# Layer 1 of a fused convolution and two-layer FFN: integer rounding of the phase, no Abs, and another place for g and its rounding

**Trace summary.** The page is one execution under the profiler, slowest core; times in us unless marked ns, Lnnn a source line. Parts: engine busy times, 40 slices in busy tenths (PEclk is TensorE's granted clock), DMA queues, the critical chain, the costliest instruction groups (busy, mean ns, idle before and its releaser), DMA issues.

```text
span 2425.9 us, 31338 instructions
## 1 busy us (share of the span) xinstructions
PE 2385.2 (98%) x10624; PEld 1960.3 (81%) x10624; DVE 1587.9 (65%) x1872; ACT 1619.6 (67%) x1970; POOL 1347.9 (56%) x589
## 2 busy tenths in 40 slices
PE   4999999999999999999999999999999999999998
PEld 3888888888888888878788888888888888888887
DVE  7888888888888888888864444444444444444443
ACT  5887888788888878878765555555555555555554
POOL 2555555555555555656665555555555555555554
PEclk9999999999999999999999999999999999999999
DMA  3010000000000000111110110110110100101100
GB/s 87 16 31 31 15 30 24 22 30 15 30 30 15 30 24 30 40 33 33 61 35 27 33 39 26 32 39 26 32 39 26 32 28 30 39 26 32 39 14 13
DMA packets 84607, 75.07 MB, mean 31 GB/s; under 512 B 26193, under 2 KB 63057, under 8 KB 84561
## 3 DMA queue, kind: packets, MB, share of 16 engines
q1 hardware_dynamic: 84561, 74.48, 10.0%
HBM read 45.10 MB, written 29.36 MB: 31 GB/s over the span
## 4 chain that ended last, share of the span: by engine, by line
PE 90%; POOL 4%; issue 3%; DVE 2%; ACT 2%; DMA 0%; SPq 0%; DVEq 0%; POOLq 0%; ACTq 0%
PE acc_a L273 27%; PE acc_b L279 18%; PE slot L254 9%; PE slot L255 9%; PE slot L257 9%; PE slot L256 9%; PE slot L258 9%; POOL g_lo L388 3%; PE slot L456 1%; PE slot L837 1%; DVE mixed L606 1%; ACT phase L550 0%; DVE g L662 0%; ACT phase L541 0%; DMA g<-in_moe_w_out 0%
## 5 line engine op out<-in xcount | busy, mean ns | idle before, releaser
L388 POOL TENSOR_TENSOR g_lo<-g,g_hi 128x1024 fp32r<-128x1024 f32 x512 | 1249.9, 2441 | 1048.5 <-DVE g_hi L376 876.8
L902 DVE SCALAR_TENSOR_TENSOR g<-phase,slot 128x1024 f32<-128x1024 f32 x256 | 312.6, 1221 | 613.9 <-ACT phase L873 595.8
L871 ACT ACTIVATE phase<-slot 128x1024 f32<-128x1024 f32 x256 | 263.4, 1029 | 495.7 <-PE slot L258 495.7
L662 DVE TENSOR_TENSOR g<-phase,slot 128x1024 f32<-128x1024 f32 x256 | 311.6, 1217 | 165.9 <-ACT phase L558 165.9
L254 PE MATMUL slot<-xa_hi,in_a_hi 128*128 128x512 f32 x1024 | 403.2, 394 | 12.3 <-DVE g L662 4.9
L541 ACT ACTIVATE phase<-slot 128x1024 f32<-128x1024 f32 x256 | 263.4, 1029 | 225.5 <-PE slot L258 224.6
L255 PE MATMUL slot<-xa_lo,in_a_hi 128*128 128x512 f32 x1024 | 399.6, 390 | 0.0
L256 PE MATMUL slot<-xa_hi,in_a_lo 128*128 128x512 f32 x1024 | 399.5, 390 | 0.0
L257 PE MATMUL slot<-xb,in_b_hi 128*128 128x512 f32 x1024 | 399.5, 390 | 0.0
L258 PE MATMUL slot<-xb,in_b_lo 128*128 128x512 f32 x1024 | 399.1, 390 | 0.0
L651 DVE SCALAR_TENSOR_TENSOR phase<-phase,slot 128x1024 f32<-128x1024 f32 x256 | 310.2, 1212 | 24.5 <-ACT phase L541 24.5
(11 more groups left out here) (81 smaller groups left out, 2427.3 us busy)
## 6 DMA issues: line engine op xcount, KB each, us to landing
x_raw<-mid SPq DMA_DIRECT2D x64, 256.0 KB, 2.8
out<-out_t SPq DMA_DIRECT2D x32, 384.0 KB, 2.6
x_raw<-in_x SPq DMA_DIRECT2D x32, 256.0 KB, 2.8
mid<-y_a SPq DMA_DIRECT2D x32, 256.0 KB, 2.1
mid<-y_b SPq DMA_DIRECT2D x32, 256.0 KB, 2.2
x_t<-mid SPq DMA_DIRECT2D x64, 128.0 KB, 3.2
x_raw<-in_x SPq DMA_DIRECT2D x64, 64.0 KB, 2.5
stage<-in_moe_w_out SPq DMA_DIRECT2D x4, 512.0 KB, 4.2
```

The lines of the kernel that those rows point to most:

```text
L388: pool.tensor_tensor(g_lo[:, c % G_BUFS, :], g[:, c % 2, :], g_hi[:, c % G_BUFS, :].bitcast(F32), ALU.subtract).then_inc(s.g_lo_ready, 1)
L662: dve.tensor_tensor(g[:, c % 2, :], phase[:, n, :], slots[n][:], ALU.mult).then_inc(s1.g_ready, 1)
L902: dve.scalar_tensor_tensor(g[:, (c + LEAD) % 2, :], phase[:, n, :], 1.0, slots[n][:], ALU.subtract, ALU.max).then_inc(s2.g_ready, 1)
```

**Timings so far.**

- time, median of 3 runs: 2430.64 us
- the profiled execution: its time, its span: 2427.7 us, 2425.9 us
- granted TensorE clock, mean: 0.998
- TensorE busy: 2385.2 us (98%)
- VectorE busy: 1587.9 us (65%)
- ScalarE busy: 1619.6 us (67%)
- GpSimd busy: 1347.9 us (56%)
- chain that ended last: TensorE, GpSimd, issue, VectorE, ScalarE: 90%, 4%, 3%, 2%, 2%

**Task.**

```python
def _attn_ref(x, weight):            # x (4, 4096, 192), weight (8, 7): a causal 7-tap convolution
    w = softmax(weight)              # per head, over the taps
...
    out = np.einsum('hk,bskhg->bshg', w, x_unf)

def _moe_ref(x, w_in, w_out):        # 16384 tokens, 192 -> 2048 -> 192
    h = x @ w_in
    g = h * np.cos(h)
    return (g @ w_out).astype(np.float32)

def _moe2_ref(x, w_in, w_out):       # the same sizes
    h = x @ w_in
    g = np.where(h > 0.0, h, 1.0 * (np.exp(np.minimum(h, 0.0)) - 1.0))
    return (g @ w_out).astype(np.float32)

x = _attn_ref(x, weight); x = _moe_ref(x, ...); return _moe2_ref(x, ...)
```

**Modification.** The rounding on ScalarE adds a quarter and writes an integer instead of adding a large constant to a float; VectorE subtracts the quarter and h from that integer, so that the sine of the result needs neither the Abs nor a bias, and both go. All eight roundings of g to g_hi in a tile are done by ScalarE (before: two of eight). The sine of pair c+3 follows in the same step as its rounding. The multiplication to g stands in the step of its own pair in steps 1 to 3, and a step later, behind the subtraction of the next pair, in steps 5 to 8, where most taps of the convolution stand; step 1 has two multiplications, step 4 none. The late order in two steps is gone on all engines, the taps are spread over steps 4 to 8, and the accumulators are copied out at the end of step 7, in which they are finished, instead of at the start of step 8.

```diff
--- before.py
+++ after.py
@@ -22,6 +22,7 @@
 
 F32 = mybir.dt.float32
 F32R = mybir.dt.float32r
+I32 = mybir.dt.int32
 ALU = mybir.AluOpType
 ACT = mybir.ActivationFunctionType
 AX_X = mybir.AxisListType.X
@@ -29,7 +30,7 @@
 P = 128
 TOK = 512
 TWO_PI = 2.0 * math.pi
-ROUND = 1.5 * 2.0**23
+QUARTER = 0.25
 LEAD = 3
 G_BUFS = 4
 
@@ -62,7 +63,6 @@
         self.h_ready = sem(f"h_ready{n}")
         self.inner = sem(f"inner{n}")
         self.reduced = sem(f"reduced{n}")
-        self.folded = sem(f"folded{n}")
         self.func = sem(f"func{n}")
         self.g_ready = sem(f"g_ready{n}")
         self.g_hi_dve = sem(f"g_hi_dve{n}")
@@ -138,7 +138,7 @@
         acc_b = ps("acc_b", [P, TOK])
 
 
-        s1 = Signals(sem, 1, hi_on_act=(6, 7))
+        s1 = Signals(sem, 1, hi_on_act=tuple(range(PAIRS)))
         s2 = Signals(sem, 2, hi_on_act=(), earlier=s1)
         ident_zero, ident_ready = sem("ident_zero"), sem("ident_ready")
         taps_loaded, taps_step, taps_exp = sem("taps_loaded"), sem("taps_step"), sem("taps_exp")
@@ -188,7 +188,6 @@
 
         stages = [phase[:, 2, :], phase[:, 0, :], phase[:, 1, :], g[:, 0, :], g[:, 1, :], stage[:]]
         STAGE_ONLY = 5
-        G_PIECES = 5
         stage_of = [0, 1, 2, 3, 4] + [STAGE_ONLY] * (2 * PIECES - STAGE_ONLY)
 
         def stage_view(m):
@@ -433,14 +432,15 @@
         slot1, before1 = slot_plan(LEAD + 1)
         slot2, before2 = slot_plan(LEAD, 1)
         assert slot2[0] == (slot1[PAIRS - 1] + 1) % 3
-        mix_steps = {3: 3, 4: 3, 5: 2, 6: 2, 7: 3, 8: 1}
+        mix_steps = {4: 4, 5: 3, 6: 2, 7: 3, 8: 2}
         assert sum(mix_steps.values()) == MIX
+        BEHIND = (5, 6, 7, 8)
+
+        def g_behind(c):
+
+            return c >= 1 and body(c)[1] in BEHIND
+
         EARLY_MIX = -(-MIX // (LEAD + 1))
-
-        def is_late(c):
-
-
-            return c >= 1 and (c + LEAD) % PAIRS in (LEAD + 2, LEAD + 3)
 
         def turn_input(pe, i, t):
 
@@ -468,13 +468,11 @@
                     pe.wait_ge(x_taken, 2 * TAKES)
                 if c == 0:
                     pe.wait_ge(w_lo, EARLY_PIECES)
-                if is_late(c):
-                    second_product(pe, s1, layers[0], i, c)
                 if pair_exists(i, c + LEAD):
                     t = (c + LEAD) // PAIRS
                     first_product(pe, s1, layers[0], slot1, before1, i, c + LEAD, x_taken,
                                   tiles(i, t + 3, TAKES) if tile_exists(i, t + 2) else None)
-                if c >= 0 and pair_exists(i, c) and not is_late(c):
+                if c >= 0 and pair_exists(i, c):
                     second_product(pe, s1, layers[0], i, c)
                 t, k = body(c)
                 if c >= 1 and k == 1 and tile_exists(i, t + 2):
@@ -538,42 +536,32 @@
                     return
                 n = slot1[c % PAIRS]
                 act.wait_ge(s1.h_ready, pairs(i, c + 1))
-                act.activation(phase[:, n, :], slots[n][:],
-                               ACT.Identity, bias=ROUND).then_inc(s1.inner, 1)
-
-            def fold(i, c):
+                act.activation(phase[:, n, :].bitcast(I32), slots[n][:],
+                               ACT.Identity, bias=QUARTER).then_inc(s1.inner, 1)
+
+            def cosine(i, c):
 
                 if not pair_exists(i, c):
                     return
                 n = slot1[c % PAIRS]
                 act.wait_ge(s1.reduced, pairs(i, c + 1))
-                act.activation(phase[:, n, :], phase[:, n, :], ACT.Abs).then_inc(s1.folded, 1)
-
-            def cosine(i, c):
-
-                if not pair_exists(i, c):
-                    return
-                n = slot1[c % PAIRS]
-                act.wait_ge(s1.folded, pairs(i, c + 1))
-                act.activation(phase[:, n, :], phase[:, n, :], ACT.Sin,
-                               bias=math.pi / 2, scale=-TWO_PI).then_inc(s1.func, 1)
+                act.activation(phase[:, n, :], phase[:, n, :], ACT.Sin, scale=-TWO_PI).then_inc(s1.func, 1)
 
             def step(i, c):
                 t, k = body(c)
                 if c == 2 - LEAD:
                     act.wait_ge(w_lo, EARLY_PIECES)
-                if c >= 1 and k == PAIRS:
+                round_turns(i, c + LEAD)
+                if not g_behind(c):
+                    g_hi_on_act(act, s1, i, c + 2)
+                cosine(i, c + LEAD)
+                if c >= 1 and k == PAIRS - 1:
                     take_output(act, i, t)
-                if not is_late(c):
-                    round_turns(i, c + LEAD)
-                fold(i, c + 2)
-                g_hi_on_act(act, s1, i, c + 1)
-                cosine(i, c + 2)
-                if is_late(c):
-                    round_turns(i, c + LEAD)
+                if g_behind(c):
+                    g_hi_on_act(act, s1, i, c + 2)
                 if c < 0:
                     hi_of_weights(EARLY_PIECES + c + LEAD)
-                if c >= 1 and k == PAIRS - 1 and piece_at(i, t, 0) is not None:
+                if c >= 1 and k == 5 and piece_at(i, t, 0) is not None:
                     hi_of_weights(piece_at(i, t, 0))
                 if c >= 1 and k == 1 and tile_exists(i, t + 1):
                     act.wait_ge(mix_step, tiles(i, t + 2, MIX))
@@ -648,7 +636,7 @@
                     return
                 dve.wait_ge(s1.inner, pairs(i, c + 1))
                 n = slot1[c % PAIRS]
-                dve.scalar_tensor_tensor(phase[:, n, :], phase[:, n, :], ROUND, slots[n][:],
+                dve.scalar_tensor_tensor(phase[:, n, :], phase[:, n, :].bitcast(I32), QUARTER, slots[n][:],
                                          ALU.subtract, ALU.subtract).then_inc(s1.reduced, 1)
 
             def activation(i, c):
@@ -663,23 +651,23 @@
 
             def step(i, c):
                 t, k = body(c)
-                if c == 1 - LEAD:
-                    dve.wait_ge(w_lo, G_PIECES)
+                if c < 2 - LEAD:
+                    dve.wait_ge(w_lo, EARLY_PIECES + c + LEAD)
                 mixes = []
                 if c >= 1 and tile_exists(i, t + 2):
                     first = sum(n for at, n in mix_steps.items() if at < k)
                     mixes = list(range(first, first + mix_steps.get(k, 0)))
-                if not is_late(c):
-                    reduce_turns(i, c + LEAD)
-                activation(i, c + 2)
-                if is_late(c):
-                    reduce_turns(i, c + LEAD)
-                if c >= 1 and k == 2 and tile_exists(i, t + 1):
+                if c >= 1 and k == 1:
+                    activation(i, c + 2)
+                reduce_turns(i, c + LEAD)
+                if g_behind(c):
+                    activation(i, c + 2)
+                elif c < 0 or 1 <= k <= 3:
+                    activation(i, c + LEAD)
+                if c >= 1 and k == 3 and tile_exists(i, t + 1):
                     lo_part_b1(dve, i, t + 1)
                 for m in mixes:
                     mix(dve, i, t + 2, m)
-                if pair_exists(i, c + 2):
-                    g_hi_on_dve(dve, s1, i, c + 2)
                 if c < 0:
                     lo_of_weights(EARLY_PIECES + c + LEAD)
                 if c < 1:
```

**Forecast.** TensorE was taken to bound layer 1, busy 997.25 of 1000 us. About half of some 16 us of its pace, plus a little at the start, gave 2430.6 - 9 = 2421.6, say 2422 us; range 2410 to 2435.

**Effect.** The edit hardly moved the run time (+0.42%).

The kernel after the change takes 2439.63 us (median; 2438.59 to 2441.69), before 2429.95 us: ratio 1.0042, 95% interval 1.0031 to 1.0053. So it is slower, by 0.4%, where 2422 us were forecast, and lies above the forecast range of 2410 to 2435 us. (The 8591.15 us among the runs of before lies far off all others and enters no comparison.)

What follows compares the result with a forecast made beforehand.

Steps and rivals of the forecast that it cites:

- about 750 and 730 of 1000 us: Layer 1: ScalarE gives 225.0 us and takes 169, falling to about 750; VectorE loses 112, to about 730; neither becomes the limit.
- the new chain fits into the steps: First product to g_lo: shorter by an Abs and a hand-over, longer by 0.35 us; about three steps of 4.53 us suffice.
- about half of a possible 16 us: TensorE in layer 1: layer 2's matmul pace (0.2226 us against 0.2257) would save some 16 us; about half was expected.
- a little was to be gained: At the start: a little gain on top of about half of the 16 us, with no separate size given.
- busy neighbours: TensorE in layer 1: beyond 2.4 us of waits on g_lo, a slightly slower pace, possibly caused by the busy other engines.
- The strongest way to the other side: Accumulators read in the step that fills them: TensorE waits 1.05 us in each of 32 tiles, about 2464 us; no separate chance.
- What the prediction assumed without a row: Rounding on ScalarE and subtraction on VectorE: the integer form should cost the same per element.

**Why the prediction was wrong.**

**What it got right.** It forecast that ScalarE and VectorE would fall to about 750 and 730 of 1000 us without this being worth anything by itself, that the new chain fits into the steps, and that about half of a possible 16 us would come back to TensorE: 2421.6 us. ScalarE and VectorE came to 753 and 743 us, and the waits for g_lo went. With the start of VectorE's loop moved by four instructions, and the work and its order as in the change, the kernel took 2420.8 us (before: 2430.31 us). So the sign was right for the work; that the size agrees within 1 us is in part luck. In the trace of that run the 23 tiles of the loop gain 8.2 us and now take 36.95 us each, the 36.96 us of a tile of layer 2, so that there all of the pace comes back and not half; the last tiles gain 2.3 us more; and the start, where a little was to be gained, loses 3.3 us (7.2 us in all between the two profiled executions, 9.5 between the medians).

**The step that failed, and the main cause.** The prediction added up engine time and waits and put the jump back to the start of VectorE's loop at nothing, without a word. In the trace of the kernel before it is nearly free (0.23 us from the branch to the next instruction). After the change five such jumps cost 20.2 us. The change removes 48 of the 307 instructions of VectorE's loop and 5 of those ahead of it, and so moves the loop. At its new place instruction packets come in every pass (21 of 8192 bytes in 210 to 960 us, none before), and at the jump back VectorE's sequencer stands 3.6 us, runs two instructions, and stands 2.4 us more. The multiplication to g that it has to do next then comes 3.5 us late, and TensorE, whose next product needs the slot that this g reads, waits 2.6 us. Behind three of the five waits it then runs slowly: behind the one at 362 us the granted clock is 0.53 from 363.2 to 366.6 us (0.50 from 363.4 us to 366.8 us; 1.00 before the wait), with matmuls 0.43 us apart where 0.23 is usual. These three tiles take 41.2 to 41.6 us, the two without it 40.4. Together a tile at the branch takes 40.4 to 41.6 us instead of 36.96: 20.2 us in five jumps, about twice what the change gains without them (9.5 us).

That it is the place and not the new order is shown three ways. One small instruction more ahead of the loop left it as it was (2440.37 us); four made it vanish (2420.8 us). The kernel before, with its loop pushed by 123 small instructions, so that the second stand again comes two instructions into it, went from 2430.31 to 2446.92 us. The order decides only how much of the stand is hidden: 3.4 us were lost per jump in the old order, 4.05 in the new one; in tiles in which the clock did not fall, 2.0 us and 3.5 us.

**The reason given for TensorE's slower pace was wrong.** The prediction read 2.4 us of waits for g_lo from the matmul's row and named busy neighbours as the possible cause of the rest of the 16 us. With the integer rounding alone in the kernel before, VectorE was as busy as before (849 us of 1000) and the tiles still went from 37.31 to 36.96 us. ScalarE was less busy there (597 us, before 806), but with the whole change and its loop moved by four instructions it had 767 us, and the tiles took 36.95 us. The waits stood in the row of the weight loads: 8.8 us for g_lo between 130 and 950 us, 0.40 us in each of 22 tiles, and none there with the rounding alone. So the gain came from the chain between a pair's first product and its g_lo, which is shorter by an Abs of 1.05 us; load on other engines is not needed to explain it.

**The start, "a little" of gain, was a loss.** The third input was turned at 58.0 us instead of 52.3. In the steps ahead of the loop the sine and g of a pair now stand ahead of splitting the weights, the last piece of which is loaded 5.1 us later. TensorE waits 12.9 us for it (before 4.7), and its mean granted clock from 42 to 57 us is 0.54 (before 0.77). With those steps in the old order, and the loop moved by four instructions, the kernel took 2418.06 us, 2.7 us less than with the loop moved alone.

**The strongest way to the other side** was named as a wait for the copy of the accumulators. It did not come: the waits for it are 3.0 us in 1000. The range, 2410 to 2435 us, would have held the kernel without its stand at the branch.

**What of the change is worth something.** The rounding alone, in the old order, takes 2415.77 us, 14 us less than before and 5 us less than the whole change with its loop put in a better place. The new order of g and its rounding gave nothing over it here: the tiles of the loop take 36.95 and 36.96 us, and of the 4.3 us between the two profiled executions 3.9 are there at the fourth input turned (95.3 and 91.4 us). So it is mostly the start that costs the 5 us, 2.7 of them by the order of the steps ahead of the loop; the rest was not tried.

**What to carry to other kernels.**

A change of a few instructions moves loops in the code, and the price of that (here 17 to 20 us of 2430) can be larger than what the change was for; so before judging an edit, look for instruction packets inside the loop and for idle time released by "issue" behind its branch, and compare at two or three places of the loop, with small instructions put ahead of it. Where TensorE's matmul rows show few waits but its pace is below that of another stage, read the waits of its weight loads. Time one part of a change alone: here one of its parts was better than the whole.

**What the runs showed of the hardware that was not expected.**

- A jump back cost VectorE's sequencer 0.23 us where no instruction packet came inside the loop, and 3.6 us plus 2.4 us where instruction packets of 8192 bytes came in every pass; a loop of 259 instructions paid this at one place and not four instructions on, and one of 307 did not pay it at its old place and did 123 instructions on, so here it was the place and not the length alone that decided. Where it paid, the second stand came one or two instructions into the loop. By the estimate above, from packets 123 to 130 records apart, the loop also lay in four blocks where it paid and in three where it did not; no run tells these two apart.
- A wait of about 2.6 us can cost TensorE more than itself: behind three of five such waits the granted clock fell to 0.50 for 3.4 us (that tile took 41.2 to 41.6 us), behind the other two, at 514 and 818 us, it stayed at 1.00 (40.4 us). With waits of 1.7 to 2.0 us, in the kernel before with its loop moved, it fell behind four of five. Windows of the kernel after around the jump (window, length, busy us of TensorE, its weight loads, VectorE, ScalarE and GpSimd with their instructions; granted clock, DMA share, GB/s):

```profile
355.00:359.00 4.00, 4.00 (x20) 3.28 (x19) 2.47 (x4) 3.04 (x3) 2.01 (x2) 1.00 0.42 102
359.00:363.20 4.20, 1.60 (x11) 1.23 (x10) 2.19 (x2) 0.94 (x1) 0.96 (x1) 1.00 0.02 5
363.20:366.60 3.40, 3.40 (x10) 2.68 (x9) 1.38 (x2) 3.31 (x7) 2.79 (x2) 0.53 0.00 0
366.60:370.00 3.40, 3.40 (x16) 2.77 (x15) 1.76 (x2) 3.17 (x6) 2.66 (x2) 0.97 0.00 0
```

- What the prediction assumed without a row came true: ScalarE wrote integers, and VectorE read them, at the speed of floats: 1017 ns for the rounding (1029 before) and 1219 ns for the subtraction (1212 before).
